# Bucketed attention with two mixing layers: the code rows are made two heads ahead, and four small jobs change engines

## What was changed

ScalarE copies each pick product as bf16 into `matches` (2 copies of 128x384 a head); GpSimd makes both sets of code rows from them. The codes of head h + 2 are made in steps 0 to 2 of head h, and head 1 and 2 in head 0. ScalarE takes over the rounding of the weights and the guarded sums, VectorE the reciprocals, in place of GpSimd's power. The values lag by 6 steps, with 4 ring slots of transposed tiles. In GpSimd's order the split of the next queries and keys goes from the first place to the last, three heads ahead; the transfers of SyncE are reordered to match, and some tiles lie elsewhere in SBUF.

```diff
-TO_VALUES = 5
+TO_VALUES = 6
+RING = 4
...
+        def code_step(s):
+            h, t = divmod(s, T)
+            return (1 + t // 3, t % 3) if h == 0 else (h + 2, t)
...
+                if h >= 2:
+                    spread_recips(h - 2)
                 if h + 1 < n_heads:
                     place(h + 1)
-                if h >= 2:
-                    spread_recips(h - 2)
-                if h + 3 < n_heads:
-                    load(h + 3)
+                if h == 0:
+                    load(3)
+                if h + 4 < n_heads:
+                    sp.wait_ge(splits, SPLITS * (h + 2))
+                    load(h + 4)
...
-            def reciprocals(h):
-                pool.wait_ge(exp_done, T * (h + 1))
-                need(pool, recips_stored, 16 * (h - 1))
-                pool.tensor_scalar(sums_eps[:, :], sums[:, h % 2, :], SOFTMAX_EPS, 1.0, ALU.add, ALU.mult).then_inc(eps_added, 1)
-                pool.wait_ge(eps_added, h + 1)
-                pool.tensor_tensor(recips[:, h % 2, :], sums_eps[:, :], minus_one[:, :], ALU.pow).then_inc(recips_done, 1)
+            def code_rows(h):
+                pool.wait_ge(misc_free, MISC_USES * (h + 1))
+                need(pool, st_ready, T * (h - 1))
+                pool.tensor_scalar(xk[h % 2][D:P, :], matches[h % 2][0:D, :], float(n_bits), 1.0, ALU.is_lt, ALU.mult).then_inc(codes_done, 1)
+                pool.wait_ge(codes_done, 2 * h - 1)
+                pool.tensor_scalar(xq[h % 2][D:P, :], matches[h % 2][D:P, :], float(n_bits), BIG, ALU.is_ge, ALU.mult).then_inc(codes_done, 1)
+                pool.wait_ge(codes_done, 2 * h)
...
             split_v(0)
+            split_qk(2)
             for h in range(n_heads + 2):
-                if h + 2 < n_heads:
-                    split_qk(h + 2)
                 if h + 1 < n_heads:
+                    code_rows(h + 1)
                     split_v(h + 1)
-                if 1 <= h <= n_heads:
-                    reciprocals(h - 1)
                 if h >= 2:
                     scale_output(h - 2)
                 if 0 <= h - FIRST_WEIGHTS < WEIGHT_PARTS:
                     weight_columns(h - FIRST_WEIGHTS)
+                if h + 3 < n_heads:
+                    split_qk(h + 3)
...
                 if t == 0:
                     pe.wait_ge(placed[b], PLACED * (h // 2 + 1))
-                    pe.wait_ge(misc_free, MISC_USES * (h + 1))
+                    need(pe, codes_done, 2 * h)
...
-                if h + 1 < n_heads:
-                    if t == 0:
-                        bit_products(h + 1)
-                    if t == 1:
-                        code_product(h + 1, 0)
-                    if t == 3:
-                        code_product(h + 1, 1)
+                code_head, step = code_step(s)
+                if code_head < n_heads:
+                    if step == 0:
+                        bit_products(code_head)
+                    if step == 1 or step == 2:
+                        code_product(code_head, step - 1)
...
-            def key_codes(h, c):
-                cols = slice(HALF * c, HALF * (c + 1))
-                act.wait_ge(misc_ready, MISC_USES * h + 2 + c)
-                act.activation(xk[h % 2][D:P, cols], m_ps[0:D, 0:HALF], ACT.Sign, scale=-1.0, bias=code_bias[0:D, 0:1])
-            def query_codes(h, c):
-                cols = slice(HALF * c, HALF * (c + 1))
-                act.activation(xq[h % 2][D:P, cols], m_ps[D:P, 0:HALF], ACT.Relu, scale=BIG,
-                               bias=code_bias[D:P, 1:2]).then_inc(misc_free, 1)
+            def evacuate_matches(h, c):
+                act.wait_ge(misc_ready, MISC_USES * h + 2 + c)
+                need(act, codes_done, 2 * (h - 2))
+                act.activation(matches[h % 2][:, HALF * c:HALF * (c + 1)], m_ps[:, 0:HALF], ACT.Copy).then_inc(misc_free, 1)
+            def weight_upper(w):
+                n = WA // WEIGHT_PARTS
+                cols = slice(w * n, (w + 1) * n)
+                if w == 0:
+                    act.wait_ge(wa_loaded, 32)
+                act.activation(wa_hi[:, cols], wa_raw[:, cols], ACT.Copy).then_inc(wa_hi_done, 1)
...
+            def guarded_sums(h):
+                act.wait_ge(exp_done, T * (h + 1))
+                need(act, recips_done, h)
+                act.activation(sums_eps[:, :], sums[:, h % 2, :], ACT.Identity, bias=sum_guard[:, 0:1]).then_inc(eps_added, 1)
...
+                if t == 1 and 1 <= h <= n_heads:
+                    guarded_sums(h - 1)
...
-                    if t == 0:
-                        threshold(h + 1)
-                    if t == 1 or t == 3:
-                        key_codes(h + 1, t // 2)
-                    if t == 2 or t == 4:
-                        query_codes(h + 1, t // 2 - 1)
+                    if step == 0:
+                        threshold(code_head)
+                    if step == 1 or step == 2:
+                        evacuate_matches(code_head, step - 1)
+                if t == 4 and 0 <= h - FIRST_WEIGHTS < WEIGHT_PARTS:
+                    weight_upper(h - FIRST_WEIGHTS)
...
-                dve.tensor_copy(wa_hi[:, cols], wa_raw[:, cols]).then_inc(wa_hi_done, 1)
+            def reciprocals(h):
+                need(dve, recips_stored, 16 * (h - 1))
+                dve.wait_ge(eps_added, h + 1)
+                dve.reciprocal(recips[:, h % 2, :], sums_eps[:, :]).then_inc(recips_done, 1)
...
-                if t == 3 and 0 <= h - FIRST_WEIGHTS < WEIGHT_PARTS:
-                    weight_upper(h - FIRST_WEIGHTS)
+                if t == 2 and 1 <= h <= n_heads:
+                    reciprocals(h - 1)
```

More of the change, by code:

```diff
@@ L81, in build @@
         minus_half = kept("minus_half", [P, T], F32)
-        minus_one = kept("minus_one", [P, T], F32)
+        sum_guard = kept("sum_guard", [P, 1], F32)
         first_weights = kept.at
@@ L105, in build @@
         after_inputs = xm_zone.at
+        part_lo = nc.alloc_sbuf_tensor_at("part_lo", [P, 2, S], F32R, offset=after_inputs)
         mix = Arena(after_inputs, end)
@@ L119, in build @@
         at = Arena(phase, xm_at)
-        raw = at("raw", [P, 2, S], F32)
         o_sb = at("o_sb", [P, 2, S], F32)
@@ L124, in build @@
         v_raw = at("v_raw", [P, 2, T, D], F32)
-        v_pair = [at("v_pair0", [P, T, P], F32R)]
+        v_pair = [at(f"v_pair{n}", [P, T, P], F32R) for n in range(3)]
         bits = [at(f"bits{n}", [P, HALF], BF16, 2) for n in range(2)]
@@ L143, in build @@
         at = Arena(shared, end)
+        raw = at("raw", [P, 2, S], F32)
         part_hi = at("part_hi", [P, 2, S], F32R)
-        part_lo = at("part_lo", [P, 2, S], F32R)
-        v_pair += [at(f"v_pair{n}", [P, T, P], F32R) for n in range(1, 3)]
+        matches = [at(f"matches{n}", [P, S], BF16, 2) for n in range(2)]
         prob = at("prob", [P, T, S], F32)
-        turned_hi = at("turned_hi", [P, 3, S], F32R)
-        turned_lo = at("turned_lo", [P, 3, S], F32R)
+        turned_hi = at("turned_hi", [P, RING, S], F32R)
+        turned_lo = at("turned_lo", [P, RING, S], F32R)
         x2 = Arena(xm_at, after_inputs)
@@ L196, in build @@
         v_splits = sem("v_splits")
+        codes_done = sem("codes_done")
         misc_ready = sem("misc_ready")
@@ L397, in split_v @@
                 pool.wait_ge(v_splits, 2 * h + 2)
-            def reciprocals(h):
-                pool.wait_ge(exp_done, T * (h + 1))
-                need(pool, recips_stored, 16 * (h - 1))
-                pool.tensor_scalar(sums_eps[:, :], sums[:, h % 2, :], SOFTMAX_EPS, 1.0, ALU.add, ALU.mult).then_inc(eps_added, 1)
-                pool.wait_ge(eps_added, h + 1)
-                pool.tensor_tensor(recips[:, h % 2, :], sums_eps[:, :], minus_one[:, :], ALU.pow).then_inc(recips_done, 1)
-                pool.wait_ge(recips_done, h + 1)
+            def code_rows(h):
[5 more added lines that the diff above has]
+                pool.wait_ge(codes_done, 2 * h)
             def scale_output(h):
@@ L541, in score_tile @@
                     pe.wait_ge(placed[b], PLACED * (h // 2 + 1))
-                    pe.wait_ge(misc_free, MISC_USES * (h + 1))
+                    need(pe, codes_done, 2 * h)
                     if h == 0:
+                        pe.wait_ge(misc_free, MISC_USES)
                         pe.wait_ge(first_codes, 2)
@@ L573, in values @@
                     for rhs, first, last in ((turned_hi, i == 0 and n == 0, False), (turned_lo, False, i == PAIRS - 1 and n == 1)):
-                        mm = pe.matmul(o_ps[:, 0:HALF], v_pair[h % 3][:, 2 * i + n, :], rhs[:, u % 3, cols], start=first, stop=last)
+                        mm = pe.matmul(o_ps[:, 0:HALF], v_pair[h % 3][:, 2 * i + n, :], rhs[:, u % RING, cols], start=first, stop=last)
                 mm.then_inc(pv_done, 1)
@@ L717, in exponential @@
                                bias=row_min[:, t:t + 1], accum_out=sums[:, h % 2, t:t + 1]).then_inc(exp_done, 1)
+            def guarded_sums(h):
+                act.wait_ge(exp_done, T * (h + 1))
```

(12 more changed lines are left out.)

## The program it belongs to

```python
q_bits = (np.einsum('bhsd,dk->bhsk', q, proj) > 0)
k_bits = (np.einsum('bhsd,dk->bhsk', k, proj) > 0)
mask = q_bucket[:, :, :, None] == k_bucket[:, :, None, :]   # the 6 bits as a number
scores = np.where(mask, scale * (q @ k.T), -1e9)
attn = exp(scores - max(scores)); attn = attn / (sum(attn) + 1e-9)
x = attn @ v                                  # heads joined: (2, 768, 512)
xk = mu_k * x + (1 - mu_k) * x_prev           # xr likewise with mu_r
x = sigmoid(xr @ w_r) * (np.maximum(xk @ w_k, 0) ** 2 @ w_v)
h = np.maximum(x @ w_in, 0); u, v = halves of h
out = (u * (w_spatial @ layernorm(v) + b_spatial)) @ w_out
```

## Where the time went without the edit

| | |
|---|---|
| median of 3 runs | 586.32 us (582.34 to 588.47) |
| profiled execution: its time, its span | 584.9 us, 583.1 us |
| granted TensorE clock, of full speed | 1.00 |
| busy in the span: TensorE matmuls, VectorE, ScalarE, GpSimd | 550.9, 363.1, 332.8, 268.7 us |
| busy from 100 to 200 us (attention): the same four | 96.3, 87.2, 89.9, 80.6 us |
| busy from 350 to 420 us (first mixing layer): the same four | 70.0, 27.4, 29.0, 5.6 us |
| longest waits of TensorE from 20 to 350 us | transposes for the remainders 4.4 us, code products for xq 4.2 us, values for the output copy 2.8 us |

### Its profile

One profiled execution on the slowest core, in us unless ns is written; L12 is line 12 of the kernel. 1 busy time (PEld: TensorE's weight loads), 2 busy tenths in 40 slices (PEclk: granted clock), 3 DMA queues, 4 the chain that ended last, 5 costly groups with the idle time before them and its releaser, 6 DMA issues.

```text
span 583.1 us, 9234 instructions
## 1 busy us (share of the span) xinstructions
PE 550.9 (94%) x3200; PEld 518.3 (89%) x3200; DVE 363.1 (62%) x593; ACT 332.8 (57%) x682; POOL 268.7 (46%) x255
## 2 busy tenths in 40 slices
PE   2899999999999999979989999999999999999997
PEld 1698999989899899959988999999988999889996
DVE  3588888888888888988977354355013564034440
ACT  2799999989899899866427454444102412224112
POOL 3737687887888783448980000000599270000000
PEclk9999999999999999999999999999999999999999
DMA  7989776766666654215000000000510000200002
GB/s 189 305 192 278 167 150 151 149 135 150 150 150 149 150 123 110 32 25 172 1 1 1 0 0 0 0 0 1 190 73 1 0 1 20 90 1 0 1 18 92
DMA packets 34216, 49.79 MB, mean 85 GB/s; under 512 B 16000, under 2 KB 18432, under 8 KB 34176
## 3 DMA queue, kind: packets, MB, share of 16 engines
q1 hardware_dynamic: 33504, 48.37, 33.1%
q10 hardware_dynamic: 672, 0.92, 0.6%
HBM read 24.06 MB, written 3.19 MB: 47 GB/s over the span
## 4 chain that ended last, share of the span: by engine, by line
PE 72%; DVE 10%; ACT 9%; issue 5%; DMA 2%; ACTq 0%; DVEq 0%; SPq 0%
PE st L602 22%; PE turn L602 14%; PE turn L559 8%; PE st L548 8%; PE o_ps L574 7%; PE o_ps L602 5%; PE m_ps L602 5%; ACT prob L716 4%; PE m_ps L527 3%; DVE turned_lo L883 2%; DVE xm_lo L910 2%; ACT turned_hi L723 2%; DVE shifted L905 2%; DVE k_lo L950 1%; DVE wa_hi L900 1%
## 5 line engine op out<-in xcount | busy, mean ns | idle before, releaser
L877 DVE TENSOR_REDUCE row_min<-st 128x1 f32<-128x768 f32 x96 | 91.4, 953 | 27.2 <-PE st L548 26.8
L883 DVE TENSOR_TENSOR turned_lo<-turn,turned_hi 128x384 fp32r<-128x384 f32 x192 | 97.7, 550 | 9.2 <-ACT turned_hi L723 8.9
L723 ACT ACTIVATE turned_hi<-turn 128x384 fp32r<-128x384 f32 x192 | 84.1, 489 | 17.2 <-PE turn L559 15.1
L716 ACT ACTIVATE prob<-st,row_min 128x768 f32<-128x768 f32 x96 | 86.9, 905 | 9.1 <-DVE row_min L877 8.3
L559 PE MATMUL turn<-ident,prob 128*128 128x128 f32 x576 | 81.4, 276 | 4.6 <-DVE turned_lo L883 4.4
L559 PEld LDWEIGHTS turn<-ident,prob 128*128 128x128 f32 x576 | 65.9, 141 | 15.9 <-issue 10.4
L574 PE MATMUL o_ps<-turned_hi,v_pair 128*128 128x384 f32 x192 | 73.2, 381 | 3.5 <-DVE o_sb L892 2.8
L455 POOL TENSOR_SCALAR x_hi<-x_t 128x384 fp32r<-128x384 f32 x16 | 9.2, 577 | 121.6 <-PE st L602 109.4
L574 PE MATMUL o_ps<-turned_lo,v_pair 128*128 128x384 f32 x192 | 64.5, 336 | 0.0
L548 PE MATMUL st<-xk,xq 128*128 128x384 f32 x192 | 50.2, 342 | 4.2 <-DMA yk<-part_lo 3.0
L548 PE MATMUL st<-yk,yq 128*128 128x384 f32 x192 | 49.5, 338 | 0.0
(11 more groups left out here) (217 smaller groups left out, 1401.9 us busy)
## 6 DMA issues: line engine op xcount, KB each, us to landing
raw<-in_q_t SPq DMA_DIRECT2D x16, 192.0 KB, 4.4
raw<-in_k_t SPq DMA_DIRECT2D x16, 192.0 KB, 4.7
xk<-part_hi SPq DMA_DIRECT2D x16, 192.0 KB
xq<-part_hi SPq DMA_DIRECT2D x16, 192.0 KB
yq<-part_lo SPq DMA_DIRECT2D x16, 192.0 KB
v_raw<-in_v SPq DMA_DIRECT2D x16, 192.0 KB, 4.7
o_moved<-o_sb SPq DMA_DIRECT2D x16, 192.0 KB
recip_b<-recip_rows SPq DMA_DIRECT2D x16, 192.0 KB, 4.7
```

Source lines behind the costliest of these rows:

```text
L716: act.activation(prob[:, g % T, :].rearrange("p (c k) -> p c k", c=2), st[g % 2][:, :, 0:HALF], ACT.Exp, scale=-1.0, bias=row_min[:, t:t + ...
L723: act.activation(turned_hi[:, u % 3, n * HALF:(n + 1) * HALF], turn[n][:, 0:HALF], ACT.Copy).then_inc(hi_done, 1)
L877: dve.tensor_reduce(row_min[:, g % T:g % T + 1], st[g % 2][:, :, 0:HALF], AX_XY, ALU.min).then_inc(min_done, 1)
L883: dve.tensor_tensor(turned_lo[:, u % 3, cols], turn[n][:, 0:HALF], turned_hi[:, u % 3, cols].bitcast(F32), ALU.subtract).then_inc(lo_done, 1)
```

## A guess before measuring

Attention heads of 14.86 us were taken to hold about 1.15 us of TensorE waiting for ScalarE and VectorE; 0.75 us less in about 15 heads, 11 us, less 1 us: 586.3 - 10 = 576 us, 8 times in 10 within 569 to 585.

## Measured

Slower: a run takes 11.1% more time than it did.

The changed kernel takes 651.84 us (median of 4 runs, 649.52 to 653.58) against 586.66 us for the kernel before, measured beside it: a ratio of 1.111 (95% interval 1.107 to 1.116). It is 65 us slower.

The account below looks back on a forecast made before the run.

Parts of the forecast that it names:

- TensorE's own work of 13.7 us a head: Attention, per head: six steps 12.3 us, bit products 1.06, two code products about 0.18 each; shorter than the head's 14.86 us.
- a step without extras: Attention on TensorE: one of a head's six steps without added work such as bit or code products, taken as 2.05 us.
- the 1.15 us of waiting for ScalarE and VectorE: Attention, every head: about 1.15 us of TensorE waiting for these two nearly full engines; two thirds, 0.75 us, expected to go.
- the 11 us that were to go: Attention: expected gain from less TensorE waiting, 0.75 us in about 15 heads, before 1 us was taken off.
- ScalarE's net relief of 0.5 us a head: Attention: four code writes (2.3 us) go; two copies (about 0.49 each), rounding (0.6) and guarded sum (0.2) come.
- VectorE's rounding, priced from three of its twelve: Attention: VectorE loses the weight rounding, 0.959 us on average, in twelve heads, and gets a reciprocal of six columns.
- GpSimd gives up a power and gets two passes of 64x768; its writes have a whole head of room: Attention, GpSimd: the swap was given no time of its own, its writes having a head of room.
- The rival of the prediction: Attention: code rows make GpSimd's chain outlast a head, scores wait; half a microsecond more, about 594 us; slower by over 1%: 0.09.
- The stages behind attention stay: After attention: the stages are bound by TensorE and keep their time.

## Afterwards

### Why the prediction was wrong

The forecast was 576 us: ScalarE and VectorE would be relieved, TensorE would wait less for them, and nothing else would come late. Measured were 651.8 us against 586.7.

The main cause is two loops of waits of 18 to 19 us a head that the change closes, where a head took 14.86 us. One goes over SyncE's list of transfers, the other over TensorE, ScalarE and GpSimd. With both cut, and all other parts of the change kept, the kernel takes 609.7 us: 42 of the 65 us are these loops. Cutting SyncE's loop alone brings 20 us (631.7 us) and the other alone 10 us (641.8 us); together they bring more than the sum, since each loop hides behind the other.

The first loop is SyncE's. In the changed order it waits for the stored reciprocals of an earlier head before it issues the six transfers that place the next head's operands. The store took 11.6 us, the issuing up to the next store 7.3 us: 18.9 us a head, with no compute engine in the circle. Before, the placing stood ahead of the wait, and most stores landed behind it unseen: SyncE waited for them 5.4 us in all from 40 to 240 us, and in the changed kernel 101.2 us from 40 to 280 us. The Trainium skill, DMA: Bandwidth & Descriptors, section Rules for kernel authors, advises to issue a transfer early and wait on its semaphore late; the trace agrees, 20 us for one such wait moved forward by six transfers.

The second loop goes over three engines. The split of the inputs did not move within GpSimd's round, though the diff takes it from the first place to the last: in a list that repeats every head, the last place of one round and the first of the next are the same, and in the kernel before, too, the split stands right behind the remainder of the weights (GpSimd's timeline, with the bit products that use this split, from TensorE's):

```profile
172.46 1.29 POOL L428 TENSOR_TENSOR wa_lo<-wa_raw,wa_hi 128x512 fp32r<-128x512 f32 x1 [0.61 <-DVE wa_hi L900]
173.85 0.91 POOL L377 TENSOR_SCALAR raw<-raw,scale 128x768 f32<-128x768 f32 x1
...
175.86 1.83 POOL L384 TENSOR_TENSOR part_lo<-raw,part_hi 128x768 fp32r<-128x768 f32 x1
...
191.81 0.42 PE L527 MATMUL m_ps<-part_hi,z_w 128*128 128x384 f32 x1
```

There the split ends at 177.69 us and the bit products come 14 us later. Codes made two heads ahead need the split one head earlier, and that room is gone: in the changed kernel a split ends at 167.50 us, and its bit products, which have waited 2.35 us for it, start at 167.56. So the loop closes. The remainder of the weights waits for their rounding, which the change moves from VectorE's step 3 to ScalarE's step 4; step 4 comes four steps behind the bit products; the bit products wait for the split, and the split stands behind the remainder. With SyncE's order put back this is 12.8 us from the bit products to the start of the rounding and 5.9 us from there over the remainder and the split to the next bit products, 18.7 us together. The loop was cut by giving the split a place ahead of the remainder, which it didn't have before; the codes made one head ahead again were not tried.

What remains with both loops cut, 22 us, is for a good part GpSimd's amount of work: its timeline is 16.7 us a head there with hardly a wait, and TensorE waits for the split 24.0 us in 11 heads. Its two code rows cost 2.78 us each; the power and the sum that it gave up cost 1.54 us together. With cheaper key rows (0.83 us) the kernel took 597.2 us. The last 11 us were not isolated: GpSimd then waits for the spread reciprocals in some heads, 12.0 us in all, and the split comes late again. The lag of six steps, the fourth slot and the new place of the code work on TensorE were never varied.

The steps of the prediction in turn:

- TensorE's own work of 13.7 us a head, 2.05 us for a step without extras: the step held, it takes 2.06 us after the change too. But the 1.15 us of waiting for ScalarE and VectorE was only a difference of lengths, 17 us in 15 heads; the trace before has 9.6 us of such waits from 14 to 250 us, less than the 11 us that were to go.
- ScalarE's net relief of 0.5 us a head: nearly held. Copies of 0.499 us, the rounding 0.638 us and the guarded sum 0.306 us make about 0.36 us less. VectorE's rounding, priced from three of its twelve, took 0.885 us on average over all, and its new reciprocal takes 0.18 us. The relief came, but no run was faster than the kernel before, so what it would be worth was not shown.
- "GpSimd gives up a power and gets two passes of 64x768; its writes have a whole head of room": this step failed in two ways. The passes were never priced; at 5.56 us they put GpSimd's 16.7 us over the head. And the room was judged by the codes alone: no wait for them shows in TensorE's waits, but the room was taken from the split, which became due a head earlier.
- The sum of the prediction had no term for SyncE's new order, nor for the split's earlier due time. That is the step that cost most, 42 us: both were in the diff, and neither list was followed from one head to the next.
- The rival of the prediction, GpSimd's chain longer than a head by half a microsecond and about 594 us, named a real mechanism but mis-sized it: GpSimd's work is 1.8 us longer than the head before. Alone, with the two loops cut, it gives 609.7 us; it is not what set the 651.8 us.
- The stages behind attention stay: held; the loss is there already when the last scores start (64.8 us).

### What to carry to other kernels

When a change moves work between engines, write out for each in-order list what stands ahead of each item now and when its result is due, and follow every wait until it comes back to its own engine: such a circle sets the period, and no engine's busy share shows it. An item can come late without moving in its list: here the split kept its place, and its user came a head earlier. A wait for a slow transfer belongs behind everything in the list that others need soon. When a cause is undone and little comes back, look for a second loop of the same length before giving up the cause: two loops of 18.9 and 18.7 us returned 20 and 10 us alone and 42 us together.

### What the runs showed of the hardware

A pass of GpSimd depends on its operation: 64x768 from bf16 took 0.83 us with add and multiply, and 2.78 us with a comparison and a multiply, or with add and max. The Trainium skill, GPSIMD Engine Reference, section Engine selection, calls elementwise passes with one input (its row is on add, multiply and max) roughly line-rate. The trace agrees for add and multiply, 0.83 us for 768 elements in a row, and not for add and max at 2.78 us; comparisons are not in that row.

A store of 3 KB as 768 pieces of 4 bytes held its semaphore back for 11.6 us between other transfers, and for 9.1 us near the end of attention (chain of waits of the changed kernel):

```profile
319.97 9.14 DMA recip_rows<-recips
```

The Trainium skill, DMA: Bandwidth & Descriptors, section Rules for kernel authors, says that a non-contiguous last dimension becomes one descriptor for each element. The profile agrees: the stretch from 318 to 335 us, with one such store, has 832 packets under 512 bytes, and the whole span 16,000, of which 16 x 768 = 12,288 would be these.

The granted clock of TensorE fell behind one idle stretch and not behind the next. In the changed kernel TensorE stood idle from about 165.2 to 167.6 us, and the stretches of 2 us behind it show a clock of 0.70 and 0.50, that is down to the 1.2 GHz level, then 0.94 and 1.00 (the columns before GB/s are the clock and the share of the DMA engines). A wait of 2.24 us in the next head, before 186.36, was not followed by a fall (last line):

```profile
166.00:168.00 2.00, 0.44 (x2) 0.44 (x3) 0.48 (x2) 0.67 (x2) 1.91 (x2) 1.00 0.03 8
168.00:170.00 2.00, 2.00 (x11) 2.00 (x10) 0.00 (x0) 0.57 (x1) 2.00 (x1) 0.70 0.12 8
170.00:172.00 2.00, 2.00 (x9) 1.90 (x8) 0.58 (x1) 0.00 (x0) 1.92 (x2) 0.50 0.00 0
...
186.00:188.00 2.00, 1.64 (x9) 1.64 (x10) 0.00 (x0) 0.27 (x1) 1.91 (x2) 1.00 0.00 0
```

Of the 65.7 us by which the profiled span grew, 45.0 are idle time of TensorE and 20.7 are busy time (550.9 to 571.6 us) with the same 3200 matmuls. The mean granted clock was 0.95 in place of 1.00, so beside the waits themselves a part of the loss goes with the lower clock behind them; no run here separates the two.

A code row on VectorE took 0.56 us in one place and 2.04 us in another of the same run (605.8 us, SyncE's order put back, the split ahead of the weights, rows on VectorE): the key rows at 150.97 us, and the query rows at 153.93 us, while GpSimd worked on the output from 153.72 to 156.0. On average the query rows took 1.14 us there, and 0.57 us in the run with nothing but the rows moved to VectorE (645.2 us). That GpSimd's work beside them makes the difference is not shown.
